# First expert tile of a routed layer: rows handled by halves, two weight pieces moved behind them

**Profiler page.** One profiled execution on the slowest core, in us unless ns is written; L12 is line 12 of the kernel. 1 busy time (PEld: TensorE's weight loads), 2 busy tenths in 40 slices (PEclk: granted clock), 3 DMA queues, 4 the chain that ended last, 5 costly groups with the idle time before them and its releaser, 6 DMA issues.

```text
span 403.2 us, 7428 instructions
## 1 busy us (share of the span) xinstructions
PE 371.2 (92%) x2792; PEld 344.3 (85%) x2792; DVE 218.5 (54%) x410; ACT 146.4 (36%) x296; POOL 135.4 (34%) x134
## 2 busy tenths in 40 slices
PE   7899999601999999999999999999999999999993
PEld 7788888501999999999999998889988899888993
DVE  6987668568275563737556696973224632233010
ACT  1556667400446373544637364521012310122000
POOL 5999872474506153260615210501100001000010
PEclk9999999955899999999999999999999999999998
DMA  6999950154958767495652702400000000100000
GB/s 195 401 399 387 381 221 2 62 198 146 383 170 343 262 250 286 163 369 180 260 199 78 274 3 51 149 2 20 29 31 0 2 20 21 39 1 2 20 36 24
DMA packets 17017, 61.06 MB, mean 151 GB/s; under 512 B 2128, under 2 KB 9808, under 8 KB 14672
## 3 DMA queue, kind: packets, MB, share of 16 engines
q10 hardware_dynamic: 2592, 29.89, 19.7%
q1 hardware_dynamic: 11952, 22.72, 16.3%
q0 software_dynamic: 2432, 7.92, 5.1%
HBM read 49.42 MB, written 11.10 MB: 150 GB/s over the span
## 4 chain that ended last, share of the span: by engine, by line
PE 86%; POOL 3%; DMA 2%; issue 2%; DVE 2%; SPq 2%; ACT 1%; DVEq 0%; ACTq 0%; POOLq 0%
PE bank L1233 24%; PE bank L1235 24%; PE bank L1234 23%; POOL xsort L523 3%; PE bank L1154 2%; PE bank L1182 2%; PE bank L1176 2%; PE bank L1195 2%; DMA vn<-in_rows_v 2%; PE bank L1213 1%; PE bank L1206 1%; PE bank L1245 1%; PE bank L1228 1%; PE bank L1164 1%; DVE split L373 1%
## 5 line engine op out<-in xcount | busy, mean ns | idle before, releaser
L368 ACT CAST split<-raw 128x1024 fp32r<-128x1024 f32 (+1 forms) x60 | 59.3, 1006 | 0.0
L1233 PE MATMUL bank<-xT,split 128*128 128x256 f32 x192 | 55.2, 287 | 3.8 <-DVE xT L936 3.8
L373 DVE TENSOR_TENSOR split<-raw,split 128x1024 fp32r<-128x1024 f32 (+1 forms) x40 | 53.1, 1349 | 3.6 <-DMA xsort<-X,cpos 1.8
L1235 PE MATMUL bank<-xT,split 128*128 128x256 f32 x192 | 55.0, 286 | 0.0
L1234 PE MATMUL bank<-xT,split 128*128 128x256 f32 x192 | 55.0, 286 | 0.0
L602 POOL DMA_INDIRECT out<-orow,cpos x12 | 11.7, 974 | 127.1 <-DVE orow L1065 127.1
L373 POOL TENSOR_TENSOR split<-raw,split 128x1024 fp32r<-128x1024 f32 (+1 forms) x20 | 46.8, 2363 | 11.4 <-ACT split L368 11.3
L1233 PE MATMUL bank<-split,h2T 128*128 128x384 f32 x144 | 48.6, 338 | 0.0
L1235 PE MATMUL bank<-split,h2T 128*128 128x384 f32 x144 | 48.2, 335 | 0.0
L1234 PE MATMUL bank<-split,h2T 128*128 128x384 f32 x144 | 48.2, 334 | 0.0
L729 ACT ACTIVATE h2T<-bank 128x512 fp32r<-128x512 f32 x36 | 21.5, 598 | 72.8 <-PE bank L1235 70.7
(11 more groups left out here) (163 smaller groups left out, 683.4 us busy)
## 6 DMA issues: line engine op xcount, KB each, us to landing
raw<-in_wexp ACTq DMA_DIRECT2D x16, 1536.0 KB, 9.1
tin<-in_rkT SPq DMA_DIRECT2D x12, 512.0 KB, 6.9
kr<-in_rows_kr SPq DMA_DIRECT2D x12, 384.0 KB, 7.5
raw<-in_wch ACTq DMA_DIRECT2D x2, 2304.0 KB, 9.5
xsort<-zeros SPq DMA_DIRECT2D x8, 388.0 KB
X<-xsort SPq DMA_DIRECT2D x8, 388.0 KB, 6.1
ysort<-yrow POOLq DMA_DIRECT2D x8, 388.0 KB, 7.2
X<-ysort SPq DMA_DIRECT2D x3, 776.0 KB, 6.1
```

Of the source, the lines that this page charges most:

```text
L368: act.copy(hi, src).then_inc(s_hi, 1)
L373: eng.tensor_tensor(lo, src, hi.bitcast(F32), ALU.subtract).then_inc(s_lop if c < POOL_CK else s_lod, 1)
L1233: pe.matmul(dst, stationary[0], moving[0], start=first, stop=False)
L1235: return pe.matmul(dst, stationary[1], moving[0], start=False, stop=last)
```

**Starting point.**

| what | value |
|---|---|
| device time, median of 3 runs | 405.97 us (405.06 to 406.09) |
| profiled execution, span | 403.2 us |
| TensorE matmul busy | 371.2 us (92%) |
| VectorE busy | 218.5 us (54%) |
| ScalarE busy | 146.4 us (36%) |
| GpSimd busy | 135.4 us (34%) |
| chain that ended last, by engine | PE 86%; POOL 3%; DMA 2%; issue 2%; DVE 2% |

**Reference program.**

```python
# 1: attention-like recurrence, B=2, H=8, S=768, Dh=48
cur = np.einsum('bhd,bhe->bhde', u[None] * kt, vt)
y[:, :, t] = np.einsum('bhd,bhde->bhe', rt, state + cur)
state = w[None, :, :, None] * state + np.einsum('bhd,bhe->bhde', kt, vt)
# 2: one expert of E=8 for each token, D=384, F=1024
h = np.maximum(x[b, s] @ w1[e], 0.0)
out[b, s] = p[e] * (h @ w2[e])
# 3: dense layer, hidden width 1536
xn = (x - mu) / np.sqrt(var + 1e-06) * g_ln
return x + np.maximum(xn @ w_ch1, 0.0) @ w_ch2
```

**Change tried.** The first tile's rows come in two DMAs of 128 rows, each with its own semaphore. TensorE transposes the first half when it has landed and signals it; ScalarE makes its high part, VectorE its low part, and then the same for the second half. VectorE splits only pieces 2 and 3 of expert 0 before that and pieces 4 and 5 after it. TensorE waits for piece 2 before the first matrix and for all pieces before the second. Besides, `load_many`, by which the engines load the counts of tiles and rows into registers, no longer asks for the bounds checks at run time to be left out.

```diff
@@ load_many
             return nc.values_load_multi_w_load_instructions(
-                meta[0:1, a:b], engines=(eng.engine,), min_val=0, max_val=most,
-                skip_runtime_bounds_check_because="counts of rows that there are, and of their tiles")[1]
+                meta[0:1, a:b], engines=(eng.engine,), min_val=0, max_val=most)[1]
@@ sync
-            sp.dma_start(xrow[:], xsort[0:MT, 0:D].rearrange("(h p) d -> p h d", p=P)).then_inc(m_first, 16)
+            for h in range(WT):
+                sp.dma_start(xrow[:, h, :], xsort[h * P:(h + 1) * P, 0:D]).then_inc(m_first[h], 16)
             sp.sem_inc(m_in, 16)
@@ scalar
+            act.wait_ge(m_half, 1)
+            act.copy(xT[:, 0, :, 0:P], bank[0][:, 0:D].rearrange("p (q t) -> p q t", q=KD)).then_inc(m_halfh, 1)
             act.wait_ge(m_t, 2)
-            xT_hi()
+            act.copy(xT[:, 0, :, P:MT], bank[1][:, 0:D].rearrange("p (q t) -> p q t", q=KD)).then_inc(m_xh, 1)
@@ vector
             dve.wait_ge(s_scat, 16 * NT)
-            for c in range(POOL_CK, CK):
+            for c in range(POOL_CK, CK - 2):
                 split_lo(dve, 0, c)
...
+            def half_lo(h):
+                q = slice(h * P, (h + 1) * P)
+                return dve.tensor_tensor(xT[:, 1, :, q], bank[h][:, 0:D].rearrange("p (q t) -> p q t", q=KD),
+                                         xT[:, 0, :, q].bitcast(F32), ALU.subtract)
...
+            dve.wait_ge(m_halfh, 1)
+            half_lo(0)
             dve.wait_ge(m_xh, 1)
-            xT_lo()
+            half_lo(1).then_inc(m_x, 1)
+            split_lo(dve, 0, CK - 2)
+            split_lo(dve, 0, CK - 1)
@@ tensor
-            pe.wait_ge(m_first, 16)
-            moe_transpose()
+            pe.wait_ge(m_first[0], 16)
+            half_transpose(0).then_inc(m_half, 1)
+            pe.wait_ge(m_first[1], 16)
+            half_transpose(1).then_inc(m_t, 1)
...
                     pe.wait_ge(m_y, n + XR)
+                    if e == 0:
+                        pe.wait_ge(s_lod, CK - POOL_CK)
                     second(n, 0, range(KF // 2))
...
-                split_done(pe, e)
+                if e == 0:
+                    pe.wait_ge(s_lop, POOL_CK)
+                    pe.wait_ge(s_lod, 1)
+                else:
+                    split_done(pe, e)
```

More of the change, by code:

```diff
@@ L272, in program @@
         m_in = sem("moe_rows_in")
-        m_first = sem("moe_first_rows_in")
+        m_first = [sem(f"moe_first_rows_in{h}") for h in range(WT)]
+        m_half = sem("moe_first_half_transposed")
+        m_halfh = sem("moe_first_half_hi")
         m_c = sem("moe_row_copied")
@@ L931, in _ @@
             tiles, before, _, behind, more = expert_regs(dve)
+            def half_lo(h):
+                q = slice(h * P, (h + 1) * P)
+                return dve.tensor_tensor(xT[:, 1, :, q], bank[h][:, 0:D].rearrange("p (q t) -> p q t", q=KD),
+                                         xT[:, 0, :, q].bitcast(F32), ALU.subtract)
             def xT_lo():
                 for h in range(WT):
-                    q = slice(h * P, (h + 1) * P)
-                    last = dve.tensor_tensor(xT[:, 1, :, q], bank[h][:, 0:D].rearrange("p (q t) -> p q t", q=KD),
-                                             xT[:, 0, :, q].bitcast(F32), ALU.subtract)
+                    last = half_lo(h)
                 last.then_inc(m_x, 1)
@@ L1223, in _, with half_transpose @@
             tiles, before, _, behind, more = expert_regs(pe)
+            def half_transpose(h):
+                for q in range(KD):
+                    last = pe.transpose(bank[h][:, q * P:(q + 1) * P], xrow[:, h, q * P:(q + 1) * P], ident[:])
+                return last
             def moe_transpose():
[L1226 to L1229, removed]
+                half_transpose(0)
+                half_transpose(1).then_inc(m_t, 1)
             def product(dst, stationary, moving, first, last):
```

**After the run.** Change in run time: +1.6%.

The kernel after takes 413.25 us (median of 4 runs, 410.57 to 413.74) against 405.52 us before (median of 4; the 405.97 us given further up is the median of three of these): a ratio of 1.0162, with a 95% interval of 1.0132 to 1.0192. It is slower, by 5.4 to 7.8 us. Measured a second time it took 410.47 us (409.64 to 413.52) against 406.06 us, a ratio of 1.0119 (1.0083 to 1.0155).

A forecast was written before the change was run, and what follows sets the result against it. VectorE was taken to bound the kernel where the change acts, nearly all TensorE after. From 405.97 us, -2.3 us for two moved pieces and 0.1 us for the checks gave 403.8 us, range 402.8 to 405.2.

The forecast's parts named there:

- What bounds the place of the change: Before the first product VectorE comes last: four weight pieces from 92.08 us, then the rows' low parts from 99.52 us.
- The sum of -2.3 us at the first product: Two weight pieces of 1.14 us each leave VectorE's chain, so TensorE's products start near 98.3 us instead of 100.58 us.
- That handling the rows by halves saves almost nothing more: At the rows' split before the first product, halves only keep ScalarE from being the next limit; almost no further gain.
- That what the first product gains reaches the end: From the first product on the chain is nearly all TensorE, so the 2.3 us gained there should reach the end.
- The price of the checks, 0.1 us: Bounds checks in the engines' queues, ahead of transposes and low parts, cost 0.1 us, given TensorE's and VectorE's slack.
- The strongest way to the other side: Checks cost over 6 us in TensorE's or VectorE's queue before the first product, giving 407.5 us; slower had chance 0.05.
- A chance of 0.05 for slower: Chance given to a slower whole kernel, beside 0.78 for faster by over 0.3% and 0.17 for within 0.3%.
- The low clock: TensorE's clock starts low in either version, with the same loss counted for both.

**Why the prediction was wrong.**

**The main cause.** The prediction was 403.8 us, a gain. Measured were 413.25 us against 405.52 us before, and 410.47 us against 406.06 us in a second measurement. The change put ten bounds checks on the sync engine, of 0.26 us each, between the load of the first tile's rows and the load of the second's. That turned the order of two loads: the second tile's rows (388 KB), asked for 0.6 us ahead of expert 2's weights (3 MB) before, are asked for 2.2 us behind them after. They took 10.1 us to land in place of 3.3 us. TensorE stood idle for 5.2 us between the first tile's two matrices, its clock fell to the lower of its two levels, and the transposes and products behind the stop cost 2.7 us more. With the checks taken off the sync engine alone the kernel took 403.61 us; with them there alone, 410.62 us; with none, and masks that bound the registers in their place, 404.22 us. With no checks and only the order of the two loads turned by a semaphore it took 411.89 us. With all the checks, but the weights asked for after the rows had landed, it took 404.71 us. The 6.4 us that the checks on the sync engine cost (410.62 against 404.22 us), less the 2.05 us that the rest of the change gains, make the 4.4 us of the second measurement; of the 7.7 us of the first, 2.9 us lay in the recurrence in the execution that was profiled, where the change does nothing.

**What bounds the place of the change: right.** The prediction said that VectorE came last, with four weight pieces of which two can go behind the rows. From VectorE's first piece to TensorE's first product it went from 8.50 to 5.86 us (6.18 us in a second profile).

**The sum of -2.3 us at the first product: right.** The traces show -2.64 and -2.32 us there, and the whole change without its checks took 404.22 us against 406.27 us for the kernel before with the same masks, 2.05 us less, which is near the 403.8 us that was forecast for the kernel.

**That handling the rows by halves saves almost nothing more: right in kind.** At the first product the halves saved 6.71 - 6.15 = 0.56 us. Moving the pieces alone, without checks, gave 404.94 us, 0.7 us from pieces and halves together, and the intervals overlap. What the prediction didn't see is that they can harm: the halves alone, without checks, gave 408.34 us, 2.1 us above the kernel before with the same masks (406.27 us). They delay the sync engine by one more issue, and in the profiled execution its rows went out only 0.08 us ahead of the weights and took 9.1 us to land. That this is the cause of the 2.1 us is likely and not shown, since that execution had no stop.

**That what the first product gains reaches the end, since the chain from there is nearly all TensorE: this step failed.** With no checks it held: 2.05 us of the 2.3 us reached the end. But the chain named TensorE because all its inputs were there in time, and it didn't say by how little. The second tile's rows had 0.6 us of margin in the order of issue. The sum left out the engine that issues them. With the checks they went out 2.18 us behind the weights, and TensorE stood idle for 5.2 us.

**The price of the checks, 0.1 us: this term failed.** It was taken from the slack of TensorE's and VectorE's queues, and there it held: with checks on all engines but the sync engine nothing was lost. The sync engine's queue wasn't looked at; it is in no row of busy time. The price there was 2.6 us of issue and, by the wrong order of the loads, 6.4 us of kernel time (410.62 against 404.22 us).

**The strongest way to the other side** named the checks, but on TensorE or VectorE and only if they cost over 6 us. The result lay beyond its 407.5 us by another road. A chance of 0.05 for slower was far too low: an unpriced term on five engines had been priced on two.

**The low clock.** The prediction counted the same loss of clock for both kernels. At the first matrix that holds to 0.3 us (from its first to its last product 10.17 us before, 10.44 us after). It left out that a new stop brings a second loss, here from 116 to 122 us at a granted clock of 0.50.

**What stays open.** The first measurement of the kernel after had three of four times above 413 us, a second one only one of six. In the one of 413.21 us that was profiled 2.9 us lie in the recurrence, where the clock fell for a while (0.83 granted from 20 to 30 us, 1.00 before). Profiled executions of three other kernels, two of them without any check, have the same delay, and the kernel before has single times of up to 410.15 us. Why that happens in some executions, and whether it is more frequent in the kernel after, was not found; no part of the change is meant to act there.

The Trainium skill, "DMA: Bandwidth & Descriptors", sections "Issuing engines are not separate DMA queues" and "Queues, rings and completion order", says that DMAs issued by different engines run on the same 16 DMA engines and that each of these takes turns between its queues. By that a small load beside a large one is stretched, and the traces agree so far: 3.3 us ahead of the weights, 9.8 to 11.2 us behind them. The turns themselves no run here shows, and they don't explain how much it is: behind the weights the rows landed 0.2 to 0.5 us after the last of 3 MB, though they are an eighth of that, and 0.5 us of order changed the time from 3.4 to 9.1 us. That stays open.

**What to carry to other kernels.**

Before a change adds anything to an engine's instruction queue, list what each queue issues next, the sync engine's too, and measure the margin between loads that share the DMA engines; a chain that names only TensorE doesn't show that margin. Where a small load that is wanted soon and a large one that is not go out within a microsecond of each other, order them by a semaphore: that alone brought the kernel with all its checks from 410.5 to 413.3 us down to 404.7 us. Price register work on every engine that does it, and keep it behind the loads that others wait for.

**What was not expected of the hardware.**

A load of 388 KB took 3.1 to 3.4 us when it was asked for 0.57 us or more ahead of 3 MB of weights, 5.3 us at 0.22 us ahead, 7.6 us at 0.16 us ahead, 9.1 us at 0.08 us ahead and 9.8 to 11.2 us behind them (the three values in between are of one trace each): half a microsecond of order decided six of landing. A bounds check of a loaded register takes 0.165 us in the queue (147 ns and 18 ns) and comes round every 0.26 us. And two ways of bounding the same registers by a mask, put into the kernel before with nothing else, differed: masks worked out anew at each use cost 4.5 us (410.78 us against 406.27 us), masks set once for each expert cost nothing (406.27 us against 406.57 us). With the first, VectorE's queue stood still for 6.2 us before the last tile, with the second for 0.9 us, which was not explained.
